# A head's last values product in a narrower form, and loads, splits and the first gather at earlier places

### What does this kernel compute?

```python
# 1: attention, B, H, S, D = 4, 8, 576, 64
scores = scale * np.matmul(q, k.transpose(0, 1, 3, 2))
scores = np.where(causal, -1000000000.0, scores)
a = np.exp(scores - scores.max(-1, keepdims=True))
a /= a.sum(-1, keepdims=True) + 1e-09
local = np.matmul(a, v)
mem_out = einsum(phi(q), M_prev) / (einsum(phi(q), z_prev)[..., None] + 1e-06)
x = g * mem_out + (1 - g) * local            # g from beta, by head

# 2: gated layer, 512 -> 1536 -> 512
xn = x / np.sqrt(np.mean(x * x, axis=-1, keepdims=True) + 1e-06) * rms_g
g = xn @ w_gate
x = (g * (1.0 / (1.0 + np.exp(-g))) * (xn @ w_val)) @ w_out

# 3: eight experts, 512 -> 1024 -> 512; a token goes to the expert of its largest logit
logits = x @ w_gate2; e_idx = np.argmax(logits, axis=1)
out[mask_e] = gate_w * eom * (np.maximum(x[mask_e] @ w1[e], 0.0) @ w2[e])
```

### What does the change do?

The values product of a head's last 64 rows writes 64 instead of 128 output rows (64 stationary columns) and 130 instead of 208 moving columns, in all 32 heads; its product with the memory writes 64 rows too. The loads of pair 1 of k and q go from SyncE's queue to ScalarE's. The second half product of the gated stage's first tile starts at the end of attention's block. The splits of the first two pieces of w_out stand ahead of the first sigmoid and around the first hidden value. The first gather of tokens is issued by GpSimd at the end of the gated stage's block, into a tile of its own, and its rows are turned before the lists are picked; VectorE copies the picked ids after the low part of the first slot.

```diff
--- before.py
+++ after.py
@@ -52,14 +52,14 @@
     return w_out[2 * c * P:2 * (c + 1) * P, :].rearrange("(k p) n -> p k n", p=P)
 
 
-def gated_products(pe, sh, b, c):
+def gated_products(pe, sh, b, c, part=None):
 
     KD, FC = H * D // P, 512
     xH, xL = sh["xH"], sh["xL"]
     gvH, gvL = (sh[n][:, :].rearrange("p (m k f) -> p m k f", m=2, k=KD) for n in ("gvH", "gvL"))
     gate, value = (sh["scores"][:, (2 * m + b) * FC:(2 * m + b + 1) * FC] for m in range(2))
     cols = slice(c * FC, (c + 1) * FC)
-    for k in range(KD):
+    for k in part or range(KD):
         first, end = k == 0, k == KD - 1
         for w, start, stop in ((gvH, first, False), (gvL, False, False)):
             pe.matmul(gate, xH[:, k, :], w[:, 0, k, cols], start=start, stop=stop)
@@ -213,9 +213,7 @@
                 sp.wait_ge(split_chain, 1)
                 stack_rows(0, q_st, None, qL)
                 sp.wait_ge(qk_split, 1)
-                load_k(1)
                 stack_rows(1, q_st, qH, qL)
-                load_q(1)
                 stack_rows(1, kH_st, kH, kH)
                 stack_rows(1, kL_st, kL, kL)
 
@@ -429,17 +427,19 @@
                     pe.wait_ge(phi_stacked, 16 * PHI_STACKS * (n + 1))
                 if g >= 2:
                     pe.wait_ge(o_ready, g - 1)
-                pe.matmul(out[:, MEM_AT + SHIFT[a]:MEM_AT + SHIFT[a] + 2 * DV], phi_st[n % 2][a][:, P * i:P * i + P],
+                pe.matmul(out[0:rows, MEM_AT + SHIFT[a]:MEM_AT + SHIFT[a] + 2 * DV],
+                          phi_st[n % 2][a][:, P * i:P * i + rows],
                           mz_hl[n % 2][:, a, :, :].rearrange("p t c -> p (t c)"),
                           start=True, stop=True, skip_group_check=True)
                 pe.wait_ge(low_done, g + 1)
+                first, wide = (0, WIDE) if i < FULL else (SHIFT[a], 2 * DV)
+                to = out[0:rows, first:first + wide]
                 for j in range(i + 1):
-                    part = slice(j * rows, j * rows + P)
-                    values = v_hl[n % 2][:, j, :, :, :].rearrange("p a t c -> p (a t c)")[:, FROM[a]:FROM[a] + WIDE]
-                    pe.matmul(out[:, 0:WIDE], pTH[g % 2][:, part], values, start=False, stop=False,
-                              skip_group_check=True)
-                    last = pe.matmul(out[:, 0:WIDE], pTL[g % 2][:, part], values, start=False, stop=(j == i),
-                                     skip_group_check=True)
+                    part = slice(j * rows, (j + 1) * rows)
+                    values = v_hl[n % 2][:, j, :, :, :].rearrange("p a t c -> p (a t c)")
+                    values = values[:, FROM[a] + first:FROM[a] + first + wide]
+                    pe.matmul(to, pTH[g % 2][:, part], values, start=False, stop=False, skip_group_check=True)
+                    last = pe.matmul(to, pTL[g % 2][:, part], values, start=False, stop=(j == i), skip_group_check=True)
                 last.then_inc(pv_done, 1)
 
             pe.wait_ge(consts_ready, 5)
@@ -462,6 +462,7 @@
             pe.wait_ge(gv_low, NCHUNK)
             pe.wait_ge(sh["xn_split"], 1)
             gated_products(pe, sh, 0, 0).then_inc(sh["gv_done"], 1)
+            gated_products(pe, sh, 1, 1, range(H * D // P // 2))
 
         @block.scalar
         def _(act):
@@ -536,8 +537,10 @@
             high_k(0)
             phi_negative(0)
             stack_low_k()
+            act.dma_start(k_raw[:, :], k_pairs[1]).then_inc(k_loaded, 16)
             phi_exponent(0)
             high_phi(0)
+            act.dma_start(q_raw[:, :], q_pairs[1]).then_inc(q_loaded, 16)
             gate_exponent()
             act.wait_ge(pads_ready, PADS)
             def square():
@@ -917,6 +920,13 @@
             pool.iota(own[:, :], [[P, 2]], base=0, channel_multiplier=1,
                       allow_small_or_imprecise_dtypes=True).then_inc(cc, 1)
             pool.memset(minus_one[:, :], -1.0).then_inc(cc, 1)
+            pool.wait_ge(sh["ids_known"], 1)
+            for par in range(2):
+                pool.wait_ge(y_stored[par], 16 * HALF)
+            pool.wait_ge(filled, 16)
+            pool.indirect_dma_start(sh["x_first"][:, :], None, y_dram[:, :],
+                                    bass.IndirectOffsetOnAxis(sh["ids_first"][:, 0:1], 0)
+                                    ).then_inc(sh["gathered"][0], 16)
 
         @block.tensor
         def _(pe):
@@ -929,7 +939,8 @@
                 if c == 0:
                     pe.wait_ge(turn_free, turn_no(t - 1, X_NEXT) + 1)
                 when_apart(pe, hid_ready, m - 1, pe_passed)
-                gated_products(pe, sh, (par + c) % 2, c).then_inc(gv_done, 1)
+                rest = range(KD // 2, KD) if is_tile(t, 0) and c == 1 else None
+                gated_products(pe, sh, (par + c) % 2, c, rest).then_inc(gv_done, 1)
 
             def turn_of(t, par, what, src, ready, count):
 
@@ -1047,10 +1058,9 @@
                 last = is_tile(t, T - 1)
                 if not last:
                     square(t + 1, 1 - par, it + par)
+                if is_tile(t, 0):
+                    out_high(1)
                 sigmoid(t, 1, par)
-                if is_tile(t, 0):
-                    out_high(0)
-                    out_high(1)
                 high(t, par, HID0, sH[:, 0:KF, :])
                 if is_tile(t, 0):
                     out_high(2)
@@ -1070,6 +1080,7 @@
                         expert_high(i)
                 copy_y(t, par, it)
 
+            out_high(0)
             sigmoid(0, 0, 0)
             both(act, body)
             for i in range(2, EXPERT_PIECES - 2):
@@ -1194,9 +1205,6 @@
                 if prev and not is_tile(t, 1):
                     add_lists(t - 2)
                 hidden(t, 1, par)
-                if is_tile(t, 0):
-                    out_low(0)
-                    out_low(1)
                 if not last:
                     normalise(t + 1, 1 - par)
                 if prev:
@@ -1224,7 +1232,9 @@
             for par in range(2):
                 dve.memset(yr[par][:, DM + NE + 1:ROW], 0.0).then_inc(zero_ready, 1)
             dve.wait_ge(gp, 8)
+            out_low(0)
             hidden(0, 0, 0)
+            out_low(1)
             both(dve, body)
             expert_low(0)
             add_lists(T - 2)
@@ -1286,6 +1296,9 @@
         ends_i = sb("ends_i", [P, NE], I32)
         ids_all = sb("ids_all", [P, SLOTS], I32)
         xg = [sb(f"xg{i}", [P, ROW]) for i in range(2)]
+
+        def x_of(j):
+            return xg[j % 2] if j else sh["x_first"]
         xT = sb("xT", [P, KD, P])
         xH, xL = (operand(n, [P, KD, P]) for n in ("cxH", "cxL"))
         h_sb = [sb(f"h_sb{c}", [P, 512]) for c in range(HC)]
@@ -1314,7 +1327,7 @@
         taken_ready = sem("taken_ready")
         ids_picked = sem("ids_picked")
         ids_ready = sem("ids_ready")
-        gathered = [sem(f"gathered{i}") for i in range(2)]
+        gathered = sh["gathered"]
         scattered = [sem(f"scattered{i}") for i in range(2)]
         x_turned = sem("x_turned")
         x_high = sem("cx_high")
@@ -1347,9 +1360,6 @@
 
         @block.gpsimd
         def _(pool):
-            pool.indirect_dma_start(xg[0][:, :], None, y_dram[:, :],
-                                    bass.IndirectOffsetOnAxis(sh["ids_first"][:, 0:1], 0)
-                                    ).then_inc(gathered[0], 16)
             pool.wait_ge(ids_ready, 1)
 
             def gather(j):
@@ -1407,15 +1417,6 @@
 
         @block.tensor
         def _(pe):
-            pe.transpose(py[:, 0:P], sh["lists"][:, 0:P], ident[:, :])
-            pe.transpose(py[0:BLOCKS - P, P:2 * P], sh["lists"][:, P:BLOCKS], ident[:, :]).then_inc(lists_turned, 1)
-            pe.wait_ge(lists_ready, 2)
-            pe.wait_ge(taken_ready, 2)
-            pe.matmul(py[:, 256:256 + SLOTS], listsT[:, 0, :], taken[:, 0, :], start=True, stop=False)
-            pe.matmul(py[:, 256:256 + SLOTS], listsT[0:BLOCKS - P, 1, :], taken[0:BLOCKS - P, 1, :], start=False,
-                      stop=True).then_inc(ids_picked, 1)
-            pe.wait_ge(tables, 2)
-
             def turn_x(j):
                 pe.wait_ge(gathered[j % 2], 16 * (j // 2 + 1))
                 if j >= 1:
@@ -1423,8 +1424,18 @@
                 if 1 <= j <= DVE_SLOTS + 1:
                     pe.wait_ge(x_ready, j)
                 for k in range(KD):
-                    mm = pe.transpose(ptx[:, k * P:(k + 1) * P], xg[j % 2][:, k * P:(k + 1) * P], ident[:, :])
+                    mm = pe.transpose(ptx[:, k * P:(k + 1) * P], x_of(j)[:, k * P:(k + 1) * P], ident[:, :])
                 mm.then_inc(x_turned, 1)
+
+            pe.transpose(py[:, 0:P], sh["lists"][:, 0:P], ident[:, :])
+            pe.transpose(py[0:BLOCKS - P, P:2 * P], sh["lists"][:, P:BLOCKS], ident[:, :]).then_inc(lists_turned, 1)
+            turn_x(0)
+            pe.wait_ge(lists_ready, 2)
+            pe.wait_ge(taken_ready, 2)
+            pe.matmul(py[:, 256:256 + SLOTS], listsT[:, 0, :], taken[:, 0, :], start=True, stop=False)
```

(17 more changed lines are left out.)

### What does the profiler show before the change?

The page is one execution under the profiler, slowest core; times in us unless marked ns, Lnnn a source line. Parts: engine busy times, 40 slices in busy tenths (PEclk is TensorE's granted clock), DMA queues, the critical chain, the costliest instruction groups (busy, mean ns, idle before and its releaser), DMA issues. The chain is left out here.

```text
span 1152.8 us, 19294 instructions
## 1 busy us (share of the span) xinstructions
PE 1085.3 (94%) x6170; PEld 911.9 (79%) x6170; DVE 613.1 (53%) x1355; ACT 441.4 (38%) x917; POOL 451.0 (39%) x496
## 2 busy tenths in 40 slices
PE   3899999999889999999999999999599999999996
PEld 3788878888778888888888888888378888888885
DVE  4899998888443344444444444444662329580510
ACT  4677777786331112211111111211333344344342
POOL 4588888887300000000000000000146768885761
PEclk9999999999999999999999999999799999999999
DMA  8788889986120000000000000001672436562100
GB/s 179 211 233 248 238 232 276 239 237 169 59 92 19 20 19 19 18 18 18 18 18 18 18 18 18 18 9 40 215 249 72 150 119 192 190 226 66 56 26 1
DMA packets 66058, 123.54 MB, mean 107 GB/s; under 512 B 9326, under 2 KB 20606, under 8 KB 65986
## 3 DMA queue, kind: packets, MB, share of 16 engines
q1 hardware_dynamic: 61650, 110.55, 32.8%
q0 software_dynamic: 4032, 11.50, 3.2%
q10 hardware_dynamic: 304, 0.57, 0.2%
HBM read 70.52 MB, written 16.14 MB: 75 GB/s over the span
## 5 line engine op out<-in xcount | busy, mean ns | idle before, releaser
L890 POOL TENSOR_SCALAR mean<-ssum 128x1 f32<-128x1 f32 x17 | 3.2, 190 | 440.7 <-ACT sq L1018 440.7
L1100 DVE TENSOR_TENSOR gs<-scores,sig 128x512 f32<-128x512 f32 x54 | 37.3, 691 | 207.1 <-ACT sig L1024 207.1
L1024 ACT ACTIVATE sig<-scores 128x512 f32<-128x512 f32 x54 | 32.3, 598 | 249.1 <-PE scores L68 249.1
L439 PE MATMUL heads_out<-v_hl,pTH 128*128 128x208 f32 x480 | 121.3, 287 | 0.0
L1602 DVE CAST wH<-w_raw 128x1024 fp32r<-128x1024 f32 x56 | 49.5, 885 | 128.3 <-PE ph L1452 84.7
L441 PE MATMUL heads_out<-v_hl,pTL 128*128 128x208 f32 x480 | 115.5, 275 | 0.0
L418 PE MATMUL turned<-ident,probs 128*128 128x128 f32 (+1 forms) x480 | 75.8, 266 | 22.4 <-DVE pTL L634 18.9
L441 PEld LDWEIGHTS heads_out<-v_hl,pTL 128*128 128x128 f32 x480 | 92.3, 192 | 0.0
L439 PEld LDWEIGHTS heads_out<-v_hl,pTH 128*128 128x128 f32 x480 | 92.1, 192 | 0.0
L951 PE MATMUL py<-woH,sH 128*128 128x512 f32 x216 | 87.3, 404 | 4.9 <-DVE sL L1111 4.9
L65 PE MATMUL scores<-gvH,xH 128*128 128x512 f32 x216 | 89.2, 413 | 2.3 <-DMA wr<-w_router 2.3
(11 more groups left out here) (219 smaller groups left out, 2884.2 us busy)
## 6 DMA issues: line engine op xcount, KB each, us to landing
w_raw<-w SPq DMA_DIRECT2D x64, 512.0 KB, 4.3
kH_st<-kH SPq DMA_DIRECT2D x64, 144.0 KB, 2.7
kL_st<-kL SPq DMA_DIRECT2D x62, 144.0 KB, 2.9
gv_raw<-gv_chunks SPq DMA_DIRECT2D x12, 512.0 KB, 5.4
v_raw<-v_pairs SPq DMA_DIRECT2D x16, 320.0 KB, 3.4
q_raw<-q_pairs SPq DMA_DIRECT2D x16, 288.0 KB, 3.4
k_raw<-k_pairs SPq DMA_DIRECT2D x16, 288.0 KB, 4.4
q_st<-qH SPq DMA_DIRECT2D x32, 144.0 KB, 2.9
```

The costliest lines, as they stand in the source:

```text
L439: pe.matmul(out[:, 0:WIDE], pTH[g % 2][:, part], values, start=False, stop=False, skip_group_check=True)
```

### What were the times without the change?

| | before |
|---|---|
| median of the timed runs | 1156.04 us |
| the profiled execution | 1154.56 us |
| its span | 1152.8 us |
| TensorE (PE) busy | 1085.3 us, 94% |
| VectorE (DVE) busy | 613.1 us, 53% |
| ScalarE (ACT) busy | 441.4 us, 38% |
| GpSimd (POOL) busy | 451.0 us, 39% |
| PE busy in 0 to 20 us | 3.54 us |
| PE busy in 300 to 350 us | 43.3 us |
| PE busy in 810 to 830 us | 8.29 us |

### What did the forecast say?

TensorE and VectorE were taken to bound attention together, with the DMA queues close behind. Attention 10, splits 3, gather 1, loads of pair 1 0.5 and half product 0 sum to 14.5 us: 1141.5 us, range 1134 to 1150.

### Faster or slower?

Run time stayed within half a per cent, down by 0.42%.

The changed kernel takes 1150.37 us (median of 11 executions, 1146.85 to 1153.53) against 1155.21 us for the kernel before (11 executions beside it). The ratio is 0.9958, 95% interval 0.9949 to 0.9968: 4.8 us faster, where 14.5 us had been forecast, with a range of 1134 to 1150.

The account below looks back on a forecast made before the run.

Parts of the forecast that it names:

- the gather: Before the expert stage: first gather moved forward lets x be turned while the tables are built; 1 us won.
- attention: Attention stage: narrower values product for a head's last 64 rows removes VectorE's 0.42 us wait; up to 13, counted 10 us.
- the half product: Ahead of the gated stage: only moves 2.8 us of work, as the stage seems to open when all engines are through; 0.
- price per product: Attention's tail: products with 64 stationary and 130 moving columns come every 0.06 to 0.07 us; tail saves about 0.45 us.
- the weight load: Attention's tail on TensorE: loading the stationary columns is probably what spaces the ten products 0.11 us apart.
- TensorE and VectorE bound the kernel together: Attention stage: both engines set the time, busy 47 and 44 to 46 us per 50 us.
- close behind: Attention: VectorE (7.9 us busy a head) and DMA queues (share 0.88 to 0.93) nearly bind too, so 10 us counted.
- The splits: Gated stage: splitting the first two output weight pieces earlier should remove TensorE's 3.27 us wait for sL; 3 us.
- The loads of pair 1: Attention: loading pair 1 of k and q on another queue; 0.5 us won.
- The rival named beforehand: Attention products keep 0.11 us spacing, no gain; work ahead of both stage changes delays ACT, VectorE 2 to 4 us: 1159 us; slower 0.04.

### Why was the prediction wrong?

The direction was right and the size was three times too large: 4.8 us measured, 14.5 forecast. Two terms of the sum failed, the gather (1 us) and attention (10 us).

**The main cause: the first gather at the end of the gated stage, forecast at 1 us won, costs about 5 us.** With the gather alone put back to where it was, the kernel took 1145.53 us, 10.4 us faster than before, where the changed kernel is 4.8 faster. With only its issue moved from the end of the gated stage to the start of the next, it took 1143.96 us. In the profiles the loss has two halves.

- The block of the gated stage stays open until the gather has landed. VectorE ended at 813.52, the gather landed at 817.1, and all engines began the expert stage at 817.4 to 817.5, 4.0 us behind VectorE's end instead of 0.3. With only the issue moved behind the boundary the stage opened after 0.3 us again. The prediction said of the half product, another part of the change, that "the stage seems to open when all engines are through", but did not apply this to GpSimd and its transfer. Since the early turn of x won 2 us behind the boundary, the net loss of this half is 1.7 us (11.4 instead of 9.7 us from the last tile's first lists product to the first expert product).
- The issue of the second gather, now behind the low part of x and next to VectorE's five low parts of weights, took 6.24 us in one profiled execution and 6.23 in a second (1.69 before), TensorE could turn its rows only 11.4 us after it began, and stood idle for 3.43 and 3.27 us. This idle time also cost clock: in the stretch behind it TensorE was granted 0.50 of its 2.4 GHz, its lower level, where the kernel with a pause of VectorE has 1.00. The second group of tokens (slot 1) starts 14.0 us behind the first (slot 0) instead of 10.8. With VectorE made to wait for a signal at this place the issue took 1.88 us, TensorE's wait was gone, and the kernel took 1145.38 us. The prediction left this step out: it had noted neither that the issue moves behind other work, nor what runs beside it.

The two rows, of the changed kernel and of the one with the pause (window, busy us of PE, PEld, DVE, ACT, POOL, then clock, DMA share, GB/s):

```profile
836.00:838.00 2.00, 2.00 (x10) 1.69 (x9) 0.95 (x2) 1.50 (x6) 0.63 (x3) 0.50 0.02 6
```

```profile
836.00:838.00 2.00, 2.00 (x10) 1.65 (x9) 2.00 (x4) 0.00 (x0) 1.05 (x1) 1.00 0.27 64
```

The sizes of the halves come from the profiles, not from the times: the kernel with the pause still has the first half's 1.7 us, yet took no longer than the one with the gather put back; four to six executions do not resolve 2 us.

Why the issue is so long is argued and not shown. It ends 0.8 us behind VectorE's five low parts, which read two operands from SBUF each. The Trainium skill, page "SBUF — State Buffer", sections "SBUF: two separate sides" and "Who interferes with whom", says that such an instruction and one of GpSimd that reads SBUF exclude each other, and that the one that starts first has the shared ports for the whole instruction. It also says that writing a transfer's descriptors was held up by copies on VectorE and not by instructions with two inputs. The traces agree with the second only in part: beside the same low parts the issue took 1.68 and 1.88 us in two other kernels and was over during the second of the five, but 6.24 us here, so by the measurement it can be long beside instructions with two inputs. GpSimd's own small operations can be held as long: one on 128 x 1 elements that takes 0.19 us elsewhere took 5.40 us in the changed kernel, beside VectorE's copies and low parts:

```profile
847.31 5.40 POOL L1395 TENSOR_TENSOR wden<-esum,eo 128x1 f32<-128x1 f32 x1
```

Why GpSimd gets its turn early in two kernels and late in this one stays open.

**Attention: 10 us forecast for the narrow product, 3.9 us measured with it alone** (1151.97 against 1155.9). Its price per product was right: one every 0.063 us, forecast 0.06 to 0.07. VectorE's wait of 0.42 us a head shrank to 0.15. The reason given, the weight load, fits: "Timing scales with column count P", says the Trainium skill, page "TensorE: Matmul & The Clock Gate", section "Step-by-step: what each phase is for", and with half the stationary columns (and 130 instead of 208 moving ones, a part that no run separates) the spacing fell from 0.115 to 0.063 us. The step that failed is the statement of what bounds the stage, "TensorE and VectorE bound the kernel together". A third chain stood level with them: k is scaled, it is split within 4.1 us, SyncE issues twelve stacking transfers in 8.7 us, only then the next k, which is used 3.7 us after its issue, 17.3 us a pair in all. ScalarE's waits for k rose from 8.4 to 18.4 us with the narrow product alone. The prediction saw the queues "close behind", but read them by their share of busy time (0.88 to 0.93), and that is not what counted: with 6% fewer bytes 17.1 us of these waits were left. With the two loads issued between the stacks of the two heads, same bytes, no such wait was left, and the narrow product was worth 9.1 us (1140.91 against 1150.03). So the forecast of 10 us was about right for a kernel whose loads are not behind the stacks.

**A wait of over 3 us for k costs twice.** In the profile of the narrow product alone TensorE idled 2.16 us after such a wait (3.33 us), and its clock was then 0.50 for about 10 us. In the second profile of the changed kernel a wait of 3.02 us, and with the gather put back one of 3.12, were followed by 2.5 and 2.6 us without work and by about 8 us at 0.50. The kernel before has no wait for k over 2.30 us in its profile, and its clock stays at 1.00 from 20 to 300 us. This fits part of the narrow product's missing gain, and of the spread of a few us between executions of one kernel; no run takes it apart.

**The splits: right.** 3 us were forecast, and TensorE's 3.27 us of idle time in the gated stage's first tile is gone; from attention's last coefficients to the last tile's first lists product the changed kernel needs 515.3 us, the kernel before 518.7. No run has the splits alone.

**The half product: 0, as forecast.** The router's weights are still waited for (2.20 us, 2.28 before): their load is issued at 304.78, again just behind the last product of attention's block, and that block is now longer by the half product's 2.8 us. No run has the half product alone.

**The loads of pair 1: 0.5 us forecast, not seen at the start.** ScalarE waits 3.67 instead of 3.78 us for the stacks there and goes on at 20.25 instead of 20.32. The kernel with all of the change but the gather won 10.4 us, and narrow product and splits account for 7.3 of them; whether these loads or the spread of the runs make up the other 3 us was not settled.

The rival named beforehand (the products keep their 0.11 us spacing, 1159 us) did not come about. Its other half, that work ahead of a stage boundary delays what is behind it by 2 to 4 us, did (3.7 us), by the gather.

### What carries over to other kernels?

Before something is moved ahead of a stage's boundary, ask what the boundary waits for. Here a gather issued there was waited for until it had landed, so its 3.7 us were paid by every engine, and issuing it just behind the boundary was 6.4 us better (1143.96 against 1150.37). Where engines look like the bound at 90%, follow also the chain of issues on the queue that feeds them once around a period: twelve issues, 8.7 us together, ahead of one load were a bound that no share of busy time showed, and changing the order was worth more (6.4 us alone, and the narrow product's gain rose from 3.9 to 9.1) than the change itself (4.8 us). When an instruction of VectorE is moved, look at what GpSimd starts from it, and beside which work of VectorE it then runs.

### What did the runs show of the hardware that was not expected?

- An indirect gather's issue on GpSimd takes 1.1 us alone, 1.5 to 2.1 us beside low parts (two SBUF operands) in most places, and 6.2 us in the changed kernel, where it ends behind five of them; small GpSimd operations of 0.2 to 0.6 us took 1.0 to 1.4 us beside the same five low parts before the change, and one of 0.19 us took 5.40 us in the changed kernel.
- The block ended 0.3 us after the gather issued in it had landed, 2.9 us after GpSimd's own instruction was through; the second profile of the same kernel and the one with the pause show the same (landing 3.6 us after the start of the issue, the next block 0.3 to 0.4 us later).
- A product of 64 stationary and 130 moving columns follows the next after 0.063 us, one of 128 and 208 after 0.115 us.
- After 2.16 us without work, up to 198.43, TensorE's granted clock was 0.50 in the two windows of 4 us from 200 on and 0.72 in the third, in the middle of attention.
- A signal that GpSimd sent behind an indirect gather arrived before the gather's issue was over: VectorE went on at 824.02, the issue is shown from 824.20 to 826.08 (spans of GpSimd are rough, but 2 us are more than that).
